# Delta-rule recurrence with two expert layers: 64x64 products of different operand halves interleaved on TensorE

**Trace summary.** How to read it: one execution, slowest core, us unless ns; L and a number is a source line. 1 busy time by engine, 2 the same in 40 slices (tenths; PEclk the granted TensorE clock), 3 DMA queues, 4 the chain that set the end, 5 groups by cost and what they waited for, 6 DMA issues and landing times.

```text
span 1404.9 us, 34313 instructions
## 1 busy us (share of the span) xinstructions
PE 1344.5 (96%) x12765; PEld 1234.7 (88%) x12766; DVE 1017.4 (72%) x1936; ACT 368.6 (26%) x883; POOL 379.0 (27%) x460
## 2 busy tenths in 40 slices
PE   7889899889999999999999999999999999999996
PEld 7779788888899899987999999999999999999996
DVE  5678787656656666678877777777777777777775
ACT  3557677530111111122121111111121111211110
POOL 1001011115444440575122221213131313131325
PEclk8999999989999999999999999999999999999998
DMA  6655454445333321100000000000000000000003
GB/s 156 134 113 135 107 139 109 121 138 183 111 121 107 108 74 63 41 12 12 23 12 22 11 22 11 23 11 22 11 22 11 22 11 22 11 22 12 11 18 117
DMA packets 101968, 85.55 MB, mean 61 GB/s; under 512 B 57521, under 2 KB 93489, under 8 KB 101873
## 3 DMA queue, kind: packets, MB, share of 16 engines
q1 hardware_dynamic: 78336, 44.62, 12.7%
q10 hardware_dynamic: 20464, 29.89, 6.7%
q0 software_dynamic: 3072, 9.71, 1.9%
HBM read 68.01 MB, written 16.18 MB: 60 GB/s over the span
## 4 chain that ended last, share of the span: by engine, by line
PE 88%; DVE 4%; issue 3%; ACT 2%; POOL 1%; DMA 1%; SPq 0%; ACTq 0%; POOLq 0%; DVEq 0%
PE bank L1022 23%; PE bank L1024 23%; PE bank L1023 23%; PE bank L785 12%; PE bank L1058 2%; PE bank L908 1%; PE bank L911 1%; ACT R L1229 1%; POOL out_dram L779 1%; PE bank L1029 1%; PE bank L919 1%; DVE sums L1909 1%; DVE x_mixed L1896 0%; DMA kt_sb<-in_kt_dram 0%; ACTq L1237 0%
## 5 line engine op out<-in xcount | busy, mean ns | idle before, releaser
L1924 DVE SCALAR_TENSOR_TENSOR y_all<-bank,aux_all,y_all 128x384 f32<-128x384 f32 x360 | 218.0, 616 | 102.4 <-PE bank L1024 100.1
L1464 ACT ACTIVATE gTh<-sums 128x512 fp32r<-128x512 f32 x192 | 110.9, 624 | 614.3 <-PE bank L1024 610.5
L1909 DVE TENSOR_TENSOR sums<-bank,sums 128x512 f32<-128x512 f32 x336 | 223.7, 688 | 59.2 <-PE bank L1024 45.8
L1022 PE MATMUL bank<-v2h,gTh 128*128 128x384 f32 x768 | 257.2, 335 | 1.4 <-DVE y_all L1924 0.7
L1024 PE MATMUL bank<-v2h,gTl 128*128 128x384 f32 x768 | 257.2, 335 | 0.0
L1023 PE MATMUL bank<-v2l,gTh 128*128 128x384 f32 x768 | 256.9, 334 | 0.0
L662 POOL TENSOR_TENSOR w_split_sb<-w_raw,w_split_sb 128x384 fp32r<-128x384 f32 (+1 forms) x98 | 110.3, 1170 | 156.4 <-ACT w_split_sb L1418 142.3
L1022 PEld LDWEIGHTS bank<-v2h,gTh 128*128 128x128 f32 x768 | 144.2, 188 | 3.9 <-DVE y_all L1924 1.0
L1023 PEld LDWEIGHTS bank<-v2l,gTh 128*128 128x128 f32 x768 | 144.2, 188 | 1.8
L1024 PEld LDWEIGHTS bank<-v2h,gTl 128*128 128x128 f32 x768 | 144.1, 188 | 0.0
L1913 DVE SCALAR_TENSOR_TENSOR gTl<-sums,gTh 128x512 fp32r<-128x512 f32 x192 | 139.4, 767 | 4.9 <-ACT gTh L1464 1.6
(11 more groups left out here) (239 smaller groups left out, 2668.0 us busy)
## 6 DMA issues: line engine op xcount, KB each, us to landing
w_raw<-in_moe_w_dram ACTq DMA_DIRECT2D x13, 1536.0 KB, 6.9
xs_in<-x_rows SPq DMA_DIRECT2D x31, 203.0 KB, 2.4
v_raw<-in_moe_w_dram SPq DMA_DIRECT2D x15, 384.0 KB, 3.1
kq_sb<-in_kq_dram SPq DMA_DIRECT2D x28, 192.0 KB, 3.7
vt_sb<-in_vt_dram ACTq DMA_DIRECT2D x20, 192.0 KB
vA_raw<-in_moe_w_dram SPq DMA_DIRECT2D x15, 256.0 KB, 2.6
kq_sb<-in_kq_dram SPq DMA_DIRECT2D x14, 256.0 KB, 6.0
x_rows<-zeros SPq DMA_DIRECT2D x15, 203.0 KB, 4.0
```

Of the source, the lines that this page charges most:

```text
L1022: pe.matmul(dst, lh, rh, start=first, stop=False)
L1464: act.activation(sum_place(gTh, k), sums[:, SUM_TILE[k]], ACT.Relu).then_inc(g_hi, 1)
L1909: dve.tensor_tensor(out_, x, y, ALU.add).then_inc(sum_ok, 1)
L1924: dve.scalar_tensor_tensor(out=a, in0=src, scalar=share, in1=a, op0=ALU.mult, op1=ALU.add).then_inc(acc_ok, 1)
```

**Timings so far.**

| | us | share |
|---|---|---|
| time, median of 3 | 1404.21 | |
| the profiled execution's span | 1404.9 | |
| PE (matmul) busy | 1344.5 | 96% |
| PEld (weight load) busy | 1234.7 | 88% |
| DVE busy | 1017.4 | 72% |
| ACT busy | 368.6 | 26% |
| POOL busy | 379.0 | 27% |
| between 206 and 228 us: PE, DVE, ACT, POOL busy | 20.48, 17.68, 15.65, 2.95 of 22 | |

**Task.**

```python
# recurrence: B=4, H=8, S=768, D=48
for t in range(S):
    y[:, :, t] = einsum('bhd,bhde->bhe', q[:, :, t], state)
    v_old = einsum('bhde,bhd->bhe', state, k_n[:, :, t])       # k_n: keys of unit length
    state = state + beta[:, :, t] * einsum('bhd,bhe->bhde', k_n[:, :, t], v[:, :, t] - v_old)
# first layer: 8 experts, each of 3072 tokens goes to its argmax expert
out[mask] = gate_w * eom * (relu(x[mask] @ w1[e]) @ w2[e])     # 384 -> 1024 -> 384
# second layer: 4 experts, every token through all of them
out += p[:, e:e + 1] * (relu(x @ w1[e]) @ w2[e])
```

**Patch.** The upload of keys and queries swaps the two partition halves, so that a product whose stationary operand is a key or a query takes rows 64 to 127 for columns 0 to 63, and the other way round. The state is stored swapped in the same way. These products are then issued in alternation, head by head, with products in the diagonal quarters: gram with solve, the state's part of the read-out with left16 and with the delta part, the query products with right16 and with the delta part. Each gram and query half has a bank of its own from chunk 3 on. The gates' transposes move ahead of the solve. The scaling of the values by the keys' lengths goes from 16 ScalarE instructions a chunk to one GpSimd product.

```diff
+        def gram_bank(n, p):
+            return bank[3] if n == 0 and p == 1 else bank[0] if n < 3 else bank[p]
+
+        def query_bank(n, p):
+            return bank[1] if n < 3 else bank[p]
...
+            def values(n):
+                pool.wait_ge(vt_in[n % NVT], 32 * (n // NVT + 1))
+                pool.wait_ge(length_ok, n + 1)
+                pool.tensor_tensor(vt_sb[:, n % NVT], vt_sb[:, n % NVT], length[:, n].unsqueeze(2).to_broadcast([128, NPAIR, D]), ALU.mult)\
+                    .then_inc(vt_ok, 2)
...
             for c in range(NC):
+                if c + 1 < NC:
+                    values(c + 1)
+                if c == 0:
+                    pool.wait_ge(p_ok, 1)
...
+            def keys(n, a, which, h):
+                return kq_sb[half_rows(CH - a, key_rows(n)), n % NKQ, which, h]
+
+            def gram_ready(n, p):
+                pe.wait_ge(k_in[n % NKQ], loads_of(n))
+                if n >= 3:
+                    pe.wait_ge(r_ok, 2 * n)
+                    pe.wait_ge(pt_ok, 2 * n - 1 + p)
+                elif n:
+                    pe.wait_ge(r_ok, 2 * n + p)
+
+            def gram_head(n, h):
+                for a in HALVES:
+                    k = keys(n, a, 0, h)
+                    last = mul(gram_bank(n, h // NH)[half_rows(a), CH * (h % NH):CH * (h % NH) + CH], k, k)
+                return last
...
+            def query_ready(n, p):
+                pe.wait_ge(q_in[n % NKQ], loads_of(n))
+                if n >= 3:
+                    pe.wait_ge(r_ok, 2 * n + p + 1)
+                elif n or p:
+                    pe.wait_ge(pt_ok, 2 * n + p)
+
+            def query_head(n, h):
+                for a in HALVES:
+                    last = mul(query_bank(n, h // NH)[half_rows(a), CH * (h % NH):CH * (h % NH) + CH], keys(n, a, 0, h), keys(n, a, 1, h))
+                return last
...
+            def solve_head(c, h):
+                for a in HALVES:
+                    e = columns(vt_sb[:, 0] if c == 0 else err, a, h)
+                    last = mul(small(3 + h // NH, a, h), Y[half_rows(a), c % NY, h], e)
+                return last
+
+            def solve_with_gram(c, p):
+                ahead = c + 3 < NC
+                if ahead:
+                    gram_ready(c + 3, p)
                 pe.wait_ge(y32_ok, c + 1)
                 if c == 0:
                     pe.wait_ge(vt_ok, 2)
...
                 else:
                     pe.wait_ge(e_ok, 2 * c + p - 1)
...
-                last.then_inc(f_mm, 1)
+                    if ahead:
+                        g = gram_head(c + 3, h)
+                    v = solve_head(c, h)
+                if ahead:
+                    g.then_inc(r_mm, 1)
+                v.then_inc(f_mm, 1)
 
...
+            def state_head(c, h):
+                for a in HALVES:
+                    last = pe.matmul(small(5 + h // NH, a, h), keys(c, a, 1, h), columns(state[:, c % 2], CH - a, h),
+                                     start=(h % NH == 0), stop=False, skip_group_check=True)
+                return last
+
+            def delta_head(c, h):
+                for a in HALVES:
+                    last = pe.matmul(small(5 + h // NH, a, h), PT[half_rows(a), c % NPT, h], columns(delta, a, h),
+                                     start=(c == 0), stop=True, skip_group_check=True)
+                return last
+
+            def delta_ready(c, p):
                 pe.wait_ge(pt_ok, 2 * c + p + 1)
                 pe.wait_ge(delta_ok, 2 * c + p + 1)
                 if c >= 1:
-                    pe.wait_ge(xt_ok, 2 * c + p - 1)
-                for h in heads(p):
+                    pe.wait_ge(state_read, 2 * c + p - 1)
+
+            def state_with_left16(c):
+                onward = c + 1 < NC
+                if onward:
+                    left16_ready(c + 1)
+                if c >= 1:
+                    pe.wait_ge(xt_ok, 2 * c - 1)
+                for i in range(NH):
                     if c >= 1:
-                        for a in HALVES:
-                            pe.matmul(small(5 + p, a, h), kq_sb[half_rows(a), c % NKQ, 1, h],
-                                      columns(state[:, c % 2], a, h), start=True, stop=False)
-                    for a in HALVES:
-                        last = pe.matmul(small(5 + p, a, h), PT[half_rows(a), c % NPT, h], columns(delta, a, h),
-                                         start=(c == 0), stop=True)
-                last.then_inc(read_mm, 1)
+                        r = state_head(c, i)
+                    if onward:
+                        z = left16_heads(i)
+                if c >= 1:
+                    r.then_inc(state_read, 1)
+                if onward:
+                    z.then_inc(z16_mm, 1)
+
+            LAG = 3
...
+            def state_with_delta(c):
+                if c >= 1:
+                    pe.wait_ge(xt_ok, 2 * c)
+                    for i in range(LAG):
+                        state_head(c, NH + i)
+                delta_ready(c, 0)
+                for i in range(NH):
+                    if c >= 1 and LAG + i < NH:
+                        r = state_head(c, NH + LAG + i)
+                    x = delta_head(c, i)
+                if c >= 1:
+                    r.then_inc(state_read, 1)
+                x.then_inc(read_mm, 1)
...
+            def query_with_right16(c):
+                ahead, onward = c + 3 < NC, c + 1 < NC
+                if ahead:
+                    query_ready(c + 3, 0)
+                if onward:
+                    pe.wait_ge(z16_ok, c + 2)
+                for i in range(NH):
+                    if ahead:
+                        q = query_head(c + 3, i)
+                    if onward:
+                        y = right16_heads(c + 1, i)
+                if ahead:
+                    q.then_inc(p_mm, 1)
+                if onward:
+                    y.then_inc(y16_mm, 1)
+
+            def query_with_delta(c):
+                ahead = c + 3 < NC
+                if ahead:
+                    query_ready(c + 3, 1)
+                delta_ready(c, 1)
+                for i in range(NH):
+                    if ahead:
+                        q = query_head(c + 3, NH + i)
+                    x = delta_head(c, NH + i)
+                if ahead:
+                    q.then_inc(p_mm, 1)
+                x.then_inc(read_mm, 1)
 
...
                     predict(c, 0)
                     predict(c, 1)
-                if ahead:
-                    gram_product(c + 3, 0)
-                solve(c, 0)
-                solve(c, 1)
-                if ahead:
-                    gram_product(c + 3, 1)
+                    gates_turned(c - 1)
+                solve_with_gram(c, 0)
+                solve_with_gram(c, 1)
                 if c >= 2:
                     ranks(c - 2, 7, 320)
-                if c >= 1:
-                    gates_turned(c - 1)
                 if onward:
                     advance(c, 0)
                     advance(c, 1)
-                    level16_left(c + 1)
-                if ahead:
-                    query_product(c + 3, 0)
-                read_out(c, 0)
-                if onward:
-                    level16_right(c + 1)
+                state_with_left16(c)
                 if c >= 1:
                     gates_product(c - 1)
-                read_out(c, 1)
+                state_with_delta(c)
+                query_with_right16(c)
+                query_with_delta(c)
                 if onward:
                     level32_left(c + 1)
                 if c >= 1:
                     gates_back(c - 1)
                 if not ahead:
                     pe.wait_ge(r_ok, 2 * NC)
+                    pe.wait_ge(pt_ok, 2 * NC)
                     keep_warm(2, 0)
-                if ahead:
-                    query_product(c + 3, 1)
                 if onward:
                     level32_right(c + 1)
...
-            def values(n, p):
-                if p == 0:
-                    act.wait_ge(vt_in[n % NVT], 32 * (n // NVT + 1))
-                    act.wait_ge(length_ok, n + 1)
-                for h in range(NH * p, NH * p + NH):
-                    last = act.activation(vt_sb[:, n % NVT, h], vt_sb[:, n % NVT, h], ACT.Copy, scale=length[:, n, h:h + 1])
...
                 ahead, onward = c + 3 < NC, c + 1 < NC
+                if c >= 1:
+                    gates_taken(c - 1)
                 if ahead:
...
-        'kq': _np.concatenate([by_dim(k), by_dim(q)], axis=2),
+        'kq': _np.concatenate([by_dim(k), by_dim(q)], axis=2)[:, ::-1],
```

More of the change, by code:

```diff
@@ L300, in fused_kernel @@
         s_ok = sem("s_ok")
+        state_read = sem("state_read")
         read_mm = sem("read_mm")
@@ L667, in _ @@
             pool.wait_ge(cleared, 3)
[L668 to L671, removed]
+            values(0)
             for c in range(NC):
+                if c + 1 < NC:
+                    values(c + 1)
+                if c == 0:
+                    pool.wait_ge(p_ok, 1)
                 shares_taken(c)
```

(106 more changed lines are left out.)

**Outcome.** The kernel now needs 1.6% more time.

The changed kernel took 1425.38 us (median; 1424.68 to 1428.68), against 1403.43 us for the kernel before in the same session: a ratio of 1.0161, with a 95% interval of 1.0136 to 1.0187. It is 22 us slower, where 1400 us had been forecast.

A forecast was written before the change was run, and what follows sets the result against it. The prediction took the recurrence to be bound by TensorE and by a loop through VectorE and DMA that caps the gain. Its terms, +11 - 9 - 6 = -4 us, gave 1400 us, range 1380 to 1415.

The forecast's parts named there:

- the four quarters work at once: Paired groups in the recurrence: TensorE loses about 5.6 us a chunk if all quarters of its array overlap; given 3 in 4.
- The rival that the quarters don't overlap: Recurrence: masking slips a further 2 to 3 us in each chunk, kernel takes 1425 us; overlap itself was given 3 in 4.
- the loop over VectorE and the DMA of the inverse blocks: Recurrence, transposes through masking, inverse, write and reads: about 19 us a chunk, up to 22, not shortened, so it caps the gain.
- The masking even comes later: Chunks 1 to 8: query product stands behind other products, adding some 1.4 us a chunk to the loop, 11 us.
- earlier scaled grams: Recurrence: about 1.3 us a chunk for SyncE's queue, so fewer late writes; entered in the sum as -9 us.
- gains of 6 us in chunk 0 and at the end of the recurrence: Real gains of 1 to 2 us in chunk 0 and in each of the last three, where nothing is fetched.
- ScalarE's scaling of the values was not on the path: Recurrence: ScalarE loses the values' scaling, which was held to be off the path; no term in the sum.
- +11 - 9 - 6 = -4: Sum in us: later masking +11, earlier scaled grams -9, gains in chunk 0 and the last three chunks -6.

**Why the prediction was wrong.**

**The main cause of the slowdown is the place of one half of the query product.** VectorE multiplies this product by a mask ("the masking"). In the changed kernel TensorE issues it behind left16, the state's part, the gates' product and half of the delta part. VectorE's list has its masking ahead of the rest of the inverse and ahead of the level products' sums, so all of these slip, and with them left32 on TensorE. From the transposes of the inverse blocks to the masking, eight chunks took 46.5 us in place of 26.9. With only that query half exchanged with a state half, the four quarters and all else kept, the kernel took 1407.2 us, not 1425.4 (ratios to the kernel before 1.0020 and 1.0161). With only that half put later in the kernel before, it took 1433.1 us against 1405.3.

**Right: the four quarters work at once, and TensorE loses about half of the paired time.** Two groups of 32 records passed in 1.03 us, where one took 0.95. The rival that the quarters don't overlap named 1425 us, which is the time that came, but not the cause.

**Right: this gain is capped by the loop over VectorE and the DMA of the inverse blocks.** With the query half early again, VectorE waited nine times for that DMA, 15.9 us, and the kernel was no faster than before with TensorE busy for 155 in place of 183 us of the same 200.

**Wrong in size: "The masking even comes later", by some 1.4 us in each of eight chunks, 11 us.** It came (46.5 - 26.9) / 8 = 2.5 us later, 19.6 us in all. Some of the difference is stalls of TensorE between products of one group, where it waits for nothing that the profile shows: 11.7 us in nine such waits at the state products, one of 1.46 us (230.73 to 232.19 us) between the transposes (227.08 us) and the masking (233.97 us) of one chunk. Why they occur was not tested; the kernel before has such stalls too (15.2 us in twelve).

**Wrong: earlier scaled grams give back about 9 us of the loop.** Nothing came back: from X32 (the transposed blocks that left32 needs) to the next transposes, eight chunks took 112.3 us after and 111.7 before. The DMA was no longer what ended last there. TensorE was, because of the step that the prediction left out: it added up TensorE's shorter work at the full clock. The late masking leaves TensorE idle for 30.3 us in eight waits ahead of left32. Around each of them the granted clock fell to 0.50 (1.2 GHz). In seven left32 already ran at it (1.97 to 2.17 in place of 1.15 us), in the last the clock fell behind left32; right32 and most of the products that predict from the state ran at it as well. With twelve filling products of ones put into that wait, the kernel took 1417.1 us (median of five from 1415.1 to 1424.6). In its profiled execution, one of 1423.4 us, the mean clock rose from 0.84 to 0.94 and this part of the loop fell to 102.4 us. The Trainium skill, in "TensorE: Matmul & The Clock Gate", section What's actually happening, puts it so: "the default state is throttled, and activity releases the throttle"; the windows of the trace after the change agree (1.00 ahead of an idle stretch of 3.31 us, 0.50 for nearly 7 us behind it). So these 9 us were not to be had with TensorE slow; whether the grams give them otherwise was not tested by itself.

**Left out: the GpSimd product.** It was taken as free. Three of VectorE's eight large products started while it ran and took 1.90 to 2.20 us, the others 1.01 to 1.03: 2.9 us in eight chunks. With the values back on ScalarE the kernel took 1423.9 us, so in sum it matters little.

**Not confirmed: gains of 6 us in chunk 0 and at the end of the recurrence.** Chunk 0 gave nothing: the transposes behind it start at 80.01 us, before at 79.85. From the transposes that close the eighth period (276.92 us; before 253.62) to the first expert product (335.61; before 317.61) the changed kernel takes 58.7 us and the kernel before 64.0, so 5.3 us do come back. But the pairing doesn't give them by itself: this stretch took 63.3 us with only the values scaled by ScalarE again, and 64.8 us with only the query half early. The prediction also held that ScalarE's scaling of the values was not on the path, and here it was. At the end of the recurrence the chain of work that ended last runs through it, and TensorE waits for ScalarE behind it (the chain, then TensorE's timeline, before):

```profile
279.40 1.00 ACT vt_sb L1251 x4
280.40 2.64 ACT w_split_sb L1349
...
283.37 0.62 PE L785 MATMUL bank<-const_sb,logits_T 96*128 96x16 f32 x4 [1.28 <-ACT logits_T L1298]
```

After the change this wait is gone; with the values back on ScalarE it is there again, 1.51 us. The granted clock of this stretch differs as well (0.91 from 280 to 300 us before, 1.00 after). How much of the 5.3 us belongs to either was not settled.

Put together: +19.6 (masking) + 2.8 (VectorE) + 0.6 (rest of the loop) + 0.2 (start) - 5.3 (end) = 17.9 us; the first expert product starts 18.0 us later. The forecast had +11 - 9 - 6 = -4.

**What to carry to other kernels.**

When products are paired for TensorE's sake, ask of each one which engine waits for it, and keep the one that another engine's in-order list needs first at the front. Making a full engine faster brings nothing while a second loop (here VectorE, memory, VectorE) is nearly as long. It then turns work into idle time, and on TensorE idle time ahead of a product on the path can be paid a second time through the clock. Filling that idle time brought some 8 us while the query half was late. With the query half early it brought nothing, though the clock rose from 0.91 to 0.99, and VectorE then waited 19.5 us for right32, which the filling delays.

**What the runs showed of the hardware.**

- 64x64 products in all four quarters, issued in alternation, ran at about 1.8 times the rate of two quarters: 64 records in 1.03 us against 32 in 0.95 us.
- Behind waits of TensorE of 2.50 and 3.31 us the granted clock was 0.50, behind the second for nearly 7 us. The fall can also come late. In the same trace left32 began at 263.91 us behind a wait of 4.21 us and still took 1.15 us; the granted clock was 1.00 up to 265 us and 0.51 in the microsecond behind it. In the kernel before with only the query half put later, left32 took 1.82 to 1.98 us in three of eight chunks and about 1.15 in the others, behind waits of up to 2.77 us; the mean clock was 0.89 where it had been 0.99.
- Of a GpSimd product of 128x768 elements and a VectorE product of 128x512, the one that started second was stretched. VectorE's took 1.91 us, where 1.02 us is the mean with the values scaled by ScalarE. The rows, VectorE's and GpSimd's timelines after the change:

```profile
88.14 1.91 DVE L1665 TENSOR_TENSOR terms<-inverse,gram 128x512 f32<-128x512 f32 x1
210.65 1.01 DVE L1665 TENSOR_TENSOR terms<-inverse,gram 128x512 f32<-128x512 f32 x1
```

```profile
87.70 1.47 POOL L675 TENSOR_TENSOR vt_sb<-vt_sb,length 128x768 f32<-128x768 f32 x1 [11.32 <-issue]
211.11 1.89 POOL L675 TENSOR_TENSOR vt_sb<-vt_sb,length 128x768 f32<-128x768 f32 x1 [0.90 <-issue]
```

In the first pair GpSimd started first and had 1.03 us left when VectorE's product began; VectorE's took 0.89 us longer. In the second VectorE started first and had 0.55 us left; its product kept its 1.01 us, and GpSimd's took 0.42 us longer than 1.47. So each excess is a little less than the time that the other had left.
